# State rows as the stationary operand in the dense layer, and two products moved from the attention into the dense layer's first quarter

## The diff under test

The four state units of each quarter go. In their place the state rows are the stationary operand: one float32 product of 4 matmuls of 512 columns in unit 1, a tanh and a subtraction of 128 x 512 at once, four transposes in unit 3, and a down product of 12 three-pass matmuls of 512 columns in unit 4, added to a sum that is transposed once at the end. A quarter now has 16 units. The first quarter's two pieces of the second batch pair leave attention steps 5 and 6 and are made in units 5 and 6 of the dense layer, and in the other quarters the same pieces go to units 5 and 6 as well. The third batch's transposed tokens are loaded ahead of the dense weights, and in two attention steps ScalarE and VectorE do other work ahead of the splitting of a piece.

```diff
-DC = 1 + B
+DC = B
-PIECES_AT = {G - 5: (0, 0), G - 4: (0, 1), G - 3: (1, 0), G - 2: (1, 1)}
+PIECES_AT = {G - 5: (0, 0), G - 4: (0, 1)}
+LATER_AT, NEXT_AT = (5, 6), (12, 14)
...
             sp.dma_start(sT[:], sT_d).then_inc(s_sT_in, 16)
-            load_xT_group(0, 0)
-            load_xT_group(0, 1)
-            sp.dma_start(xn[:, 0], xn_d[0]).then_inc(s_xn[0], 16)
-            load_x(1)
+            for b in range(2):
+                load_xT(b)
+                load_xn(b)
+            load_xT(2)
             for s in range(HF):
                 load_w1(0, s)
+            load_xn(2)
+            load_xT(3)
+            load_xn(3)
             for s in range(HF):
                 load_w2(0, s)
-            for b in range(2, B):
-                load_x(b)
...
             for i in range(G):
                 probs1_lo(i)
                 if i - 1 in PIECES_AT:
+                    if i + 2 < G:
+                        reciprocal2(i + 2)
+                        shift1(i + 2)
                     m_lo(0, *PIECES_AT[i - 1])
-                if i + 2 < G:
+                elif i + 2 < G:
                     shift1(i + 2)
                     reciprocal2(i + 2)
...
+            def state_up_dense(hb, first):
+                for s in range(HF):
+                    pe.wait_ge(s_w1in[s], (hb + 1) * 16)
+                pe.wait_ge(s_ms, m_count(hb, 0, 2))
+                for k in range(KT):
+                    last = mm(su_ps[:], x_st[:, k, :], st1[:, 0:HF, k, :], start=(k == 0), stop=(k == KT - 1))
+                last.then_inc(s_stu, 1)
...
+            def state_down_dense(hb):
+                pe.wait_ge(s_w2, hb * HF + HF)
+                pe.wait_ge(s_stlo, hb + 1)
+                for s in range(HF):
+                    mm(sd_ps[:], hst[:, 0, s, :], w2h[:, s, :], start=(s == 0), stop=False)
+                    mm(sd_ps[:], hst[:, 0, s, :], w2l[:, s, :], start=False, stop=False)
+                    last = mm(sd_ps[:], hst[:, 1, s, :], w2h[:, s, :], start=False, stop=(s == HF - 1))
+                last.then_inc(s_sdn, 1)
...
                     if i >= 2:
                         pe.wait_ge(s_hs, hb * DS + i - 1)
-                    if j:
-                        up_batch(hb, i)
-                    else:
-                        up_states(hb, i)
-                    if j == 2 and s % 2 == 0 and not first:
-                        m_ready(hb, 1, s // 2)
-                    if j == 4 and s % 2 == 0 and not last:
-                        m_ready(hb + 1, 0, s // 2)
+                    if i == 1 and first:
+                        pe.wait_ge(s_xst, G)
+                    up_batch(hb, i)
+                    if i == 1:
+                        state_up_dense(hb, first)
+                    if i == 3:
+                        state_turn_dense(hb)
+                    if i == LATER_AT[0]:
+                        pe.wait_ge(s_sacc, hb + 1)
+                    if i in LATER_AT:
+                        m_ready(hb, 1, LATER_AT.index(i))
+                    if i in NEXT_AT and not last:
+                        m_ready(hb + 1, 0, NEXT_AT.index(i))
+                    if i == 2 * HF and last:
+                        state_final_turn()
                     if i >= 2:
                         down_dense(hb, i - 2)
-                    if j == 2 and s % 2 == 0 and not first:
-                        m_piece(hb, 1, s // 2)
+                    if i == 4:
+                        state_down_dense(hb)
+                    if i in LATER_AT:
+                        m_piece(hb, 1, LATER_AT.index(i))
...
             pe.wait_ge(s_a1s, G)
-            pe.wait_ge(s_xst, G)
             dense(0, first=True)
```

More of the change, by code:

```diff
@@ L17 @@
 DH = 2 * DENSE
-DC = 1 + B
+DC = B
 DS = DC * HF
-BS = DS - HF
 SB = B * NS
@@ L115, in build @@
         x_st = sb("state_tokens", [P, KT, SB])
-        h_st = sb("state_tokens_hidden", [P, NH, SB])
+        hst = sb("state_rows_hidden_T", [P, 2, HF, SB], f32r)
         share(end_e2, end)
@@ L167, in build @@
         reads = sb("state_reads", [P, G, D])
+        sacc = sb("state_rows_sum", [P, DM])
+        hs_s = sb("state_rows_hidden", [P, HF * P])
         share(end_sums, end_sums)
@@ L202, in build @@
         up_c, up_d = bank[4], bank[5]
+        su_ps = sd_ps = mpsum[0]
+        st_ps = mpsum[1]
         lgpsum = (bank[0], bank[2])
@@ L251, in build @@
         s_hs = sem("hidden_split")
+        s_stu = sem("state_rows_up_ready")
+        s_sth = sem("state_rows_tanh_ready")
+        s_sg = sem("state_rows_minus_tanh_ready")
+        s_stT = sem("state_rows_turned")
+        s_sthi = sem("state_rows_turned_hi_ready")
+        s_stlo = sem("state_rows_turned_split")
+        s_sdn = sem("state_rows_down_ready")
+        s_sacc = sem("state_rows_added")
+        s_sft = sem("state_rows_sum_turned")
+        s_sfin = sem("state_rows_final")
         s_acc0 = sem("acc_zeroed")
@@ L375, in chunk_final @@
         def chunk_final(c, k=KT):
-            return KT * (1 + (DH - 1) * DC + c + 1) + k
+            return KT * (1 + (DH - 1) * DC + c) + k
         def ups_done(c):
-            return (DH - 1) * DS + (c + 2) * HF
+            return (DH - 1) * DS + (c + 1) * HF
         @block.sync
@@ L387, in load_xT_group, with load_xT @@
                              xT_d[b, :, 2 * g:2 * g + 2]).then_inc(s_xT[2 * (b % 2) + g], 16)
-            def load_x(b):
+            def load_xT(b):
                 for g in range(2):
@@ L393, in load_x, with load_xn @@
                     load_xT_group(b, g)
+            def load_xn(b):
                 if b >= 2:
@@ L404, in _ @@
             sp.dma_start(sT[:], sT_d).then_inc(s_sT_in, 16)
-            load_xT_group(0, 0)
-            load_xT_group(0, 1)
-            sp.dma_start(xn[:, 0], xn_d[0]).then_inc(s_xn[0], 16)
-            load_x(1)
+            for b in range(2):
+                load_xT(b)
+                load_xn(b)
+            load_xT(2)
             for s in range(HF):
                 load_w1(0, s)
+            load_xn(2)
+            load_xT(3)
+            load_xn(3)
             for s in range(HF):
                 load_w2(0, s)
-            for b in range(2, B):
-                load_x(b)
-            with sp.Fori(0, DH - 1) as hb:
+            for hb in range(DH - 1):
                 sp.wait_ge(s_m, m_count(hb, 1, 1) + 1)
+                sp.wait_ge(s_stu, hb + 1)
                 for s in range(HF):
-                    sp.wait_ge(s_up, hb * DS + s + 1)
                     load_w1(hb + 1, s)
                 for s in range(HF):
-                    sp.wait_ge(s_up, hb * DS + s + 4)
+                    sp.wait_ge(s_w2, hb * HF + s + 1)
                     load_w2(hb + 1, s)
@@ L557, in _ @@
             w1_lo_of(0, 0, 1)
-            pool.wait_ge(s_xsh, 1)
-            minus(xsl[:].rearrange("p k n -> p (k n)"), acc[:, 2 * KT * S:2 * KT * S + KT * SB],
-                  xsh[:].rearrange("p k n -> p (k n)").bitcast(f32)).then_inc(s_xsl, 1)
             w2_lo_of(0, 0)
@@ L564, in _ @@
             w1_lo_of(0, 1, 1)
+            pool.wait_ge(s_xsh, 1)
+            minus(xsl[:].rearrange("p k n -> p (k n)"), acc[:, 2 * KT * S:2 * KT * S + KT * SB],
+                  xsh[:].rearrange("p k n -> p (k n)").bitcast(f32)).then_inc(s_xsl, 1)
             x_lo(0, X11)
@@ L685, in _ @@
                     exp2(i + 2)
-                if i - 1 in PIECES_AT:
-                    m_hi(0, *PIECES_AT[i - 1])
                 sread_copy(i)
@@ L690, in _ @@
                     probs2_T(i + 1)
+                if i - 1 in PIECES_AT:
+                    m_hi(0, *PIECES_AT[i - 1])
                 if i + 3 < G:
@@ L696, in _ @@
                     exp1(i + 2)
-                if i == HF:
-                    w2_hi(0, 0)
             state_tokens(G - 1)
[L701 to L706, removed]
+            w2_hi(0, 0)
             def hidden_dense(hb, i):
[L710 to L713, removed]
+                n = hb * DS + i
+                act.wait_ge(s_up, n + 1)
+                if i == 2:
+                    act.wait_ge(s_sg, hb + 1)
                 nc.scalar.activation(th[:], hpsum[i % 2][:], ACT.Tanh).then_inc(s_tanh, 1)
@@ L716, in hidden_dense, with state_tanh, state_hi @@
                 nc.scalar.copy(hh[:, i % NH], g_h[:, i % 2]).then_inc(s_hh, 1)
+            def state_tanh(hb):
+                act.wait_ge(s_stu, hb + 1)
+                nc.scalar.activation(th[:], su_ps[:], ACT.Tanh).then_inc(s_sth, 1)
+            def state_hi(hb):
+                act.wait_ge(s_stT, hb + 1)
+                nc.scalar.copy(hst[:, 0], st_ps[:].rearrange("p (f n) -> p f n", f=HF)).then_inc(s_sthi, 1)
             def dense(hb, first=False, last=False):
@@ L721, in dense @@
                     j, s = i // HF, i % HF
-                    if j:
-                        hidden_dense(hb, i)
-                    else:
-                        hidden_states(hb, i)
-                    if j == 0 and s < HF - 1:
-                        w2_half_hi(hb, s + 1)
```

(138 more changed lines are left out.)

## What the kernel has to compute

```python
a = softmax(scale * x @ state.T);   xread = a @ state      # token rows
a2 = softmax(scale * state @ x.T);  sread = a2 @ x         # state rows
x = concatenate([xread, sread], axis=2)                    # 2304 x 512 after reshaping
h = x @ w_in
x = (h - tanh(h)) @ w_out
# experts: P = sinkhorn(exp(x @ w_gate));  out = sum_e P[:, e] * (relu(x @ w1[e]) @ w2[e])
```

## Baseline

| what | value |
| --- | --- |
| median of 3 runs | 1776.3 us |
| the profiled execution, its own time | 1776.34 us |
| span of the profiled execution | 1774.5 us |
| TensorE busy | 1756.0 us, 99% of the span |
| VectorE, ScalarE, GpSimd busy | 64%, 31%, 42% |
| chain of work that ended last | TensorE 97%, VectorE 1%, DMA 1%, ScalarE 1% |
| granted TensorE clock | 9 tenths or more in all 40 slices |
| attention, until the dense layer's first matmul | 49.84 us |

### Its profile

One profiled execution on the slowest core, in us unless ns is written; L12 is line 12 of the kernel. 1 busy time (PEld: TensorE's weight loads), 2 busy tenths in 40 slices (PEclk: granted clock), 3 DMA queues, 4 the chain that ended last, 5 costly groups with the idle time before them and its releaser, 6 DMA issues.

```text
span 1774.5 us, 24194 instructions
## 1 busy us (share of the span) xinstructions
PE 1756.0 (99%) x8617; PEld 1437.8 (81%) x8617; DVE 1133.1 (64%) x1595; ACT 552.5 (31%) x854; POOL 741.7 (42%) x430
## 2 busy tenths in 40 slices
PE   7999999999999999999999999999999999999999
PEld 3887878778888888888888888888888888888887
DVE  6555555557866666666656667766666666666665
ACT  6333334532222223232222224223323223223231
POOL 3100001834444444444444456545545545545541
PEclk9999999999999999999999999999999999999999
DMA  6101020011111111111111111211111111111111
GB/s 244 48 1 48 0 83 1 1 37 36 48 48 48 48 47 47 35 42 40 47 47 47 47 47 47 101 48 48 47 54 64 47 47 47 47 59 59 47 47 59
DMA packets 26688, 89.29 MB, mean 50 GB/s; under 512 B 3088, under 2 KB 3088, under 8 KB 25872
## 3 DMA queue, kind: packets, MB, share of 16 engines
q1 hardware_dynamic: 26640, 88.63, 14.2%
HBM read 84.16 MB, written 4.46 MB: 50 GB/s over the span
## 4 chain that ended last, share of the span: by engine, by line
PE 97%; DVE 1%; DMA 1%; ACT 1%; issue 0%; POOL 0%; SPq 0%; POOLq 0%
PE bank L1417 13%; PE bank L1419 13%; PE bank L1418 13%; PE bank L1401 11%; PE bank L1402 11%; PE bank L1403 11%; PE bank L1363 3%; PE bank L1365 3%; PE bank L1364 3%; PE bank L1347 2%; PE bank L1349 2%; PE bank L1348 2%; DMA xT<-xT 1%; PE bank L1436 1%; PE bank L1336 1%; PE bank L1435 1%
## 5 line engine op out<-in xcount | busy, mean ns | idle before, releaser
L1089 DVE SCALAR_TENSOR_TENSOR yacc<-bank,gate_now,yacc 128x512 f32<-128x512 f32 x500 | 375.0, 750 | 248.6 <-PE bank L1419 247.7
L508 POOL TENSOR_TENSOR experts_w_even<-experts_w_even_whole,experts_w_even 128x1024 fp32r<-128x1024 f32 x96 | 231.2, 2409 | 251.3 <-ACT experts_w_even L779 212.6
L508 POOL TENSOR_TENSOR experts_w_odd<-experts_w_odd_whole,experts_w_odd 128x1024 fp32r<-128x1024 f32 x96 | 231.9, 2416 | 218.3 <-ACT experts_w_odd L779 168.4
L793 ACT ACTIVATE experts_hidden<-experts_hidden_whole 128x512 fp32r<-128x512 f32 x192 | 121.4, 632 | 540.6 <-DVE experts_hidden_whole L1149 287.4
L508 POOL TENSOR_TENSOR experts_w_even_whole<-experts_w_even_whole 128x256 f32<-128x256 f32 (+1 forms) x96 | 102.5, 1068 | 340.7 <-DMA experts_w_even_whole<-e 328.2
L1115 DVE SCALAR_TENSOR_TENSOR experts_hidden<-experts_hidden_whole,experts_hidden 128x512 fp32r<-128x512 f32 x192 | 235.2, 1225 | 0.7 <-ACT experts_hidden L793 0.7
L1417 PE MATMUL bank<-experts_w_odd,experts_hidden 128*128 128x512 f32 x512 | 199.5, 390 | 0.1
L1417 PE MATMUL bank<-experts_w_even,experts_hidden 128*128 128x512 f32 x512 | 199.4, 390 | 0.0
L1419 PE MATMUL bank<-experts_w_odd,experts_hidden 128*128 128x512 f32 x512 | 199.2, 389 | 0.0
L1419 PE MATMUL bank<-experts_w_even,experts_hidden 128*128 128x512 f32 x512 | 199.2, 389 | 0.0
L1418 PE MATMUL bank<-experts_w_even,experts_hidden 128*128 128x512 f32 x512 | 199.2, 389 | 0.0
(11 more groups left out here) (166 smaller groups left out, 3025.1 us busy)
## 6 DMA issues: line engine op xcount, KB each, us to landing
experts_w_even_whole<-e SPq DMA_DIRECT2D x64, 512.0 KB, 3.2
experts_w_odd_whole<-e SPq DMA_DIRECT2D x64, 512.0 KB, 3.2
st<-w SPq DMA_DIRECT2D x32, 256.0 KB, 4.6
xT<-xT SPq DMA_DIRECT2D x8, 512.0 KB, 9.2
xn<-xn SPq DMA_DIRECT2D x4, 1024.0 KB, 8.0
out<-yacc SPq DMA_DIRECT2D x9, 256.0 KB, 2.0
out<-yacc SPq DMA_DIRECT2D x2, 1024.0 KB, 4.7
sT<-sT SPq DMA_DIRECT2D x1, 256.0 KB, 2.6
```

The costliest lines, as they stand in the source:

```text
L508: return nc.gpsimd.tensor_tensor(out, a, b, ALU.subtract)
L793: nc.scalar.activation(hidden(g, i, j, 0), src, ACT.Relu).then_inc(s_hi, 1)
L1089: last = v.scalar_tensor_tensor(yacc[:, t], src[:], gcur[:, i:i + 1], yacc[:, t], ALU.mult, ALU.add)
```

## A guess before measuring

TensorE was taken to bound the dense layer without gaps, while in the attention it also waits for others. The terms -0.3 - 4.0 + 2.2 + 2.8 = +0.7 us gave 1777.0 us, range 1773.2 to 1780.2.

## On the chip

Slower: a run takes 0.57% more time than it did.

The kernel became slower: 1786.19 us median (1783.93 to 1788.58, 6 runs) against 1776.34 us of before, a ratio of 1.0057 with a 95% interval of 1.0046 to 1.0068. The profiled execution took 1786.53 us with a span of 1784.7 us, 10.2 us over the span before, and its mean granted TensorE clock was 0.997 where before it was 1.000.

The account below looks back on a forecast made before the run.

Parts of the forecast that it names:

- The waits between the adjacent pieces: Units 5 and 6, ahead of the down product: new TensorE idle time of some 0.7 us a quarter, 2.8 us in all.
- the splitting time: Units 5 and 6: a piece is split 3.1 us after it starts, read from the attention (46.60 to 49.70).
- The attention: Ahead of the dense layer, which started at 49.84 us before: it was to end 4.0 us earlier.
- the pieces and the state rows that leave the tail: Attention's tail: a piece and its splitting leave, token matmuls no longer wait for the last state rows; about 1.7 us won.
- the loads and VectorE's new order: Attention: the 2.06 us wait for xT goes, counted as 1.5 us won, plus 0.8 us for VectorE's new order.
- The pieces made in the dense layer: Saturated dense layer: the two pieces moved from the attention cost 1.1 us each, 2.2 us.
- The state rows: Dense layer: 0.2 us a quarter given back, about 0.8 in all; the final transposes take 0.5; net -0.3 us.
- The strongest way to a slower end named in the forecast: VectorE holds the attention's exit, only 1.7 us won, waits between pieces over 1 us each: about 1781 us; slower had 0.13.

## Looking back

### Why the prediction was wrong

The prediction was 1777.0 us, no change; the time was 1786.19 us, above its range of 1773.2 to 1780.2.

**The main cause of the slower time** is an order on GpSimd in the last quarter, and it is the step that failed: the prediction counted as new waits in the dense layer only those between the two pieces in units 5 and 6, and put a wait for the moved state rows at nothing, with no word on the engines that read them. The experts need a low part of the state rows, and GpSimd makes it. In the kernel before, the state rows' last sum came early in the quarter, and GpSimd had made the low part by 310.05 us. With the state rows as the stationary operand their sum is turned by TensorE and copied by VectorE only in unit 8, and ScalarE copies it in unit 10. The change also moved GpSimd's subtraction back, behind its work on the experts' weights, but left it ahead of the sums of token blocks. GpSimd stood 4.79 us, the sums came late, and through ScalarE's copy, a tanh and VectorE's additions TensorE stood 4.63 us and ran the next 12 matmuls in 5.14 us in place of 2.82: about 7 us together. With that one subtraction moved behind the sums the kernel took 1779.24 us in place of 1786.19, and neither the wait nor the slow matmuls were left. ScalarE's late place had a part in it: the rows lay ready at 325.3 us and were copied at 333.45. No run moved that copy.

**The waits between the adjacent pieces** were foreseen, and their mechanism was right, but the size was not: 0.7 us a quarter were forecast, and with the wait put later in the down product the quarters were 1.32 to 1.41 us shorter, 5.5 us in four. That kernel took 1781.53 us in place of 1786.19. The mis-sized term is the splitting time. It was read off the attention's tail, 3.1 us, where VectorE was free; in the dense layer VectorE has 2.48 us of output sums ahead of the split, and it took 3.7 us. The first matmul behind the wait costs 0.1 us more. The last quarter's cost and these waits together are more than the whole loss: with both taken away, the subtraction moved and the wait put later, the kernel took 1773.34 us, 0.9984 of before (0.9974 to 0.9994).

**The attention** was forecast to end 4.0 us earlier, and in the profiled execution it did (45.86 against 49.84). That the number was met is partly luck: the three other profiled kernels with the same attention started the dense layer at 46.23, 47.36 and 47.38, 2.5 to 3.6 us earlier than before. The one at 47.36 stood 1.5 us behind the changed kernel already at 18.51 us, and the one at 47.38 was 1.0 us slower behind that point, with a granted clock of 0.50 from 44 us on. The split into terms was wrong as well: the forecast gave 1.7 us to the pieces and the state rows that leave the tail, and 2.3 us to the loads and VectorE's new order. Counted from the third transposition of scores (16.51 us before), where the early differences lie behind, the attention took 33.33 us before, 28.86 in the changed kernel and 31.72 with the two pieces back in it. So taking the two pieces out is worth 2.9 us, because in the new order each of them waits 1.54 us for a split, and all the rest 1.6.

**The pieces made in the dense layer** were put at 2.2 us; with the subtraction moved and the wait put later, the dense layer took 306.65 us with the two pieces in it and 303.92 with them in the attention, a difference of 2.7.

**The state rows** were forecast to give back 0.3 us net. In the kernel without the two waits and with the two pieces back in the attention, so that little but this part of the change is left in the dense layer, it took 303.92 us against 307.02: 3.1 us less. A quarter is 0.62 us shorter (76.96 against 77.58 us, 125.07 to 202.65), where 0.2 were forecast: the up product takes about 3.4 us, the down product 2.7 and the four transposes under 0.5. Waits of 0.22 and 0.60 us for VectorE's sums in the last quarter before, which the forecast passed over, are gone too.

**The clock** was no term of the forecast. In the profiled execution the dense layer's first 12 matmuls took 4.45 us; with GpSimd's subtraction moved, after the same tail of the attention, they took 2.85 (47.36 to 50.21). That is 1.6 us that some executions have and others don't.

The account of the profiled execution against the one before, from these differences: -4.0 (start of the dense layer) +1.6 (clock there) +5.5 (waits between pieces) +7.1 (last quarter) +2.7 (two pieces) -3.1 (state rows) +0.5 (after the dense layer: 1418.1 us against 1417.6) = +10.3 us, where the spans differ by 10.2. The forecast had -4.0 +2.8 +2.2 -0.3 = +0.7: it lacked the 7.1 us and the 1.6, and had the waits between pieces 2.7 us and the state rows' gain 2.8 us too small; the rest, 0.5 us each, is the two pieces and the stage behind the dense layer.

The strongest way to a slower end named in the forecast, an attention held up by VectorE with longer waits between the pieces, at 1781 us, was half right: the waits were longer, the attention was not held up.

### What to carry to other kernels

When a result becomes final later than before, look through the program order of every engine that reads it, the lightly loaded ones too: an engine at 41% load (GpSimd here) that waits for it in front of other work passes the delay on, and three engines further TensorE stood 4.63 us. The time that a hand-over takes must be read where it will happen, with what stands ahead of it on that engine: the same splitting took 3.1 us in one place and 3.7 in another. A wait may be put behind work that doesn't depend on it, inside a group of matmuls as well as ahead of it: nine matmuls ahead of the wait gave 1.3 to 1.4 us a quarter.

### What the runs showed of the hardware

After an idle time of 4.63 us TensorE came back at the lower of its two clock levels (granted clock 0.50 from 351.8 to 356.8 us), its 512-column matmuls 0.43 us apart in place of 0.23; with only the wait in unit 6 moved it came back from the same 4.63 us at that level too, with distances of 0.43 us until 351.0 us and of 0.23 from 351.3 on. The Trainium skill, "TensorE: Matmul & The Clock Gate", section "Wait — 56ns, not 53.3ns?", gives 426.7 ns from start to start for 512 columns at 1.2 GHz and 215.7 ns at 2.4 GHz. The trace agrees at the lower level; at the upper its 0.227 us are a little longer.

Around the dense layer's start the clock fell in two of the four profiled executions with the same order of work and the same idle times of 0.9, 1.2 and 0.3 us ahead of it: in the changed kernel (0.54 from 46 to 49.5 us) and with the wait in unit 6 moved (0.50 there, and 0.50 already from 44 to 46 us, at the end of the 1.2 us of idle time), not with the subtraction moved and not with both (1.00). With the two pieces back in the attention, behind waits of 1.54 us each, it stayed at 1.00. What decides it is open. Waits of 1.06 to 1.14 us in the saturated dense layer never lowered it.

A float32 product of 4 matmuls of 512 columns took 3.03 us to the next matmul, and the matmul behind it came 0.64 us before its own successor in place of 0.23, so that the whole cost is about 3.4 us. The three-pass matmuls of 512 columns, 0.227 us apart, make 15 in that time, 3.75 for each float32 one.
